# Twenty-eight address pads on TensorE, two blocks no longer split, and a second chunk handed over in thirds

## The chip, the core and the metric

The kernel runs on one core of a Trainium2 chip. The metric is the device time of one execution in microseconds (us). One core has TensorE (PE, matmuls, with its weight loads shown as PEld), VectorE (DVE), ScalarE (ACT), GpSimd (POOL) and SyncE (SP, which issues the DMAs). Each engine has a sequencer that takes instructions in program order, holds them at semaphore waits and hands them to the engine. The sequencer's own work (waits, register operations, no-operations) does not occupy the engine, but it takes the sequencer's time.

## What is computed

A gated linear attention over 4 batches, 8 heads, 768 steps and head width 48, then two MLPs over its 3072 rows of 384:

```python
for t in range(S):
    state = f[:, :, t, :, None] * state + np.einsum('bhd,bhe->bhde', k[:, :, t], v[:, :, t])
    y[:, :, t] = np.einsum('bhd,bhde->bhe', q[:, :, t], state)
...
xn = x / rms * rms_g                       # rms over the row of 384
x = (silu(xn @ w_gate) * (xn @ w_val)) @ w_out      # d_ff 1536
h = x @ w_in                               # d_ff 2048
out = np.where(h >= 1, h, np.where(h <= -1, 0, (h + 1) ** 2 / 4)) @ w_out2
```

f is the sigmoid of f_logit. All inputs are fp32.

## The kernel before

**Numbers in two parts.** Each operand of the large matmuls is split into a rounded part (`high`) and its rest (`low`), and three products are added: high*high, low*high, high*low. So a `gate` or a `value` of one slice of 128 hidden columns is 9 matmuls (3 slices of the 384 rows times 3 products), and a `project_out` is 9 more.

**Tiles and chunks.** The 3072 rows are 24 chunks of 128 rows. The attention works chunk by chunk. The first MLP works on tiles of 2, 3, 3, 4, 4, 4, 4 chunks (`SIZES`), which are 256, 384, 384 and 512 columns wide on TensorE. The second MLP works on six tiles of 512 columns in a loop, and carries no attention.

**Carried blocks.** While the first MLP works on tile i, the attention of tile i+1 (`following`) is carried along in slots: slice j of the 12 slices has the slots 3j, 3j+1 and 3j+2. On TensorE `gated_mlp` runs, for each j: `gate(i, j)`, slot 3j, `value(i, j)`, slot 3j+1, `project_out(i, j-1)`, slot 3j+2. A chunk's attention on TensorE is `attend`: 16 small matmuls of the state (`attend_state`, L485), 16 of the update (L514), 48 of the values (L525), and with `scores_next` the 16 products of the next chunk's scores (`score`, L462). In the trace each fp32 matmul of L485, L514 and L462 stands as two, so a block with scores is 144 matmuls and 144 weight loads, 288 instructions, and a block without is 224. For tiles of three chunks the blocks are due in the slots 12, 20 and 27 (`BLOCKS_3`), with a `score_alone` in slot 5; for tiles of four in the slots 7, 14, 20 and 27 (`BLOCKS_4`), with a `score_alone` in slot 1, which is after `value(i, 0)`. The block of slot 27 has no scores.

**The split.** `APART` names two blocks, (following tile 2, chunk 1) and (following tile 3, chunk 2), both due in slot 20. Their `attend_state` runs two slots sooner, in slot 18, between `gate` and `value`, and the rest in slot 20:

```python
sooner = APART.get((i, c), 0)
if sooner and slot == due - sooner:
    attend_state(begin(i) + c, c)
if slot == due:
    attend(begin(i) + c, c, scores_next=c + 1 < len(blocks), state_done=sooner > 0)
```

**The order** of every engine is written out by hand; nothing is scheduled. TensorE's program is fetched from memory in pieces of 16 KB, which are 256 instructions of 64 bytes.

**The start.** The chunks 0 and 1 form tile 0, and nothing can be carried before them. Their attention runs alone in `first_attention`. For chunk 1 the end of it is a chain over four engines: POOL makes 1/rms, DVE scales the rows with it (`normalise`, L1101), TensorE turns them in three transposes (`turn_x`, L536), ACT rounds them to `x_hi` (`round_x`, L779), DVE makes the rest `x_lo` (`rest_x`, L1126), and `gate(0, 0)` starts (L599). After that DVE splits the second weight slice (`split_wb(1)`, L1302), scales the keys of chunk 2 (`decay_k(2, 0)`, L1042, L1047 and L1050), and multiplies the gate (`use_gate(0, 0)`, L1310), for which `gate(0, 1)` waits.

Of the kernel before, what the change touches and what calls it, by code (L numbers as in the profile page):

```python
# [23 lines left out]
P = 128  # L24
# [44 lines left out]
BLOCKS_4 = 7, 14, 20, 27  # L69
APART = {(2, 1): 2, (3, 2): 2}  # L70
STAGE, STAGES = 3, 5
# [9 lines left out]
def build(nc, qkf, v, v_rows, rms_g, wb, wc, out, y_rows, kd_dram, x_dram):  # L81
    ctx = ExitStack()
    with ctx:
# [77 lines left out]
        score_ps = pair_ps[:, :, 0:2 * UP].rearrange("s r (a t) -> s r a t", a=NP // 2)  # L161
        turned_x = gate_ps, val_ps
        update_ps = pair_ps[:, :, 2 * UP:2 * UP + 2 * D]
# [6 lines left out]
        raw_loaded = sem("raw_loaded")  # L170
        raw_second_loaded = sem("raw_second_loaded")
        v_loaded = sem("v_loaded")
        v_second_loaded = sem("v_second_loaded")
# [23 lines left out]
        x_hi_ready = sem("x_hi_ready")  # L197
        x_lo_ready = sem("x_lo_ready")

        wide_ready = sem("wide_ready")  # L200
# [44 lines left out]
        def f_part(raw):  # L245
            return raw[:, QK:RW]
# [36 lines left out]
        with nc.Block() as block:  # L283
# [3 lines left out]
            def _(sp):  # L287
# [68 lines left out]
                sp.dma_start(raw[:, 0:QK], qkf[0, :, 0:QK]).then_inc(raw_loaded, 16)  # L356
                sp.dma_start(raw_second, qkf[1]).then_inc(raw_second_loaded, 16)
                load_v(0)
# [78 lines left out]
            def _(pe):  # L437
# [50 lines left out]

                def attend(n, c, scores_next=False, state_done=False):

# [16 lines left out]
                    if scores_next:  # L507
                        pe.wait_ge(qd_ready, n + 2)
                        pe.wait_ge(kd_ready, n + 2)
                    if not state_done:  # L510
                        attend_state(n, c)
                    for p in range(NP):
# [40 lines left out]
                def attend_tile(i, slot, blocks):  # L553
                    for c, due in enumerate(blocks):
                        sooner = APART.get((i, c), 0)
                        if sooner and slot == due - sooner:
                            attend_state(begin(i) + c, c)
                        if slot == due:
                            attend(begin(i) + c, c, scores_next=c + 1 < len(blocks), state_done=sooner > 0)

# [17 lines left out]
                def first_attention():  # L578

                    pe.wait_ge(f_loaded, 16)  # L580
                    keep_warm(WARM_START)
                    turn_kd(0, acc[:, 1, :])
                    score_alone(0, 0)
                    keep_warm(WARM_SCORES)
                    attend(0, 0)
                    turn_kd(1, acc[:, 1, :])
                    score_alone(1, 1)
                    turn_x(0, turned_x[0])
                    attend(1, 1)
                    keep_warm(WARM_LAST)  # L590
                    turn_x(1, turned_x[1])

# [117 lines left out]
                first_attention()  # L710
                gate(0, 0)
                gated_mlp(0, 1, second_tile)
# [13 lines left out]
            def _(act):  # L726
                def sigmoid_f(n, raw=raw):
# [3 lines left out]
                    elif n == 0:  # L731
                        act.wait_ge(f_loaded, 16)
                    elif n == 2:
                        act.wait_ge(raw_loaded, 32)
# [92 lines left out]
                def attention_4(i, slot):  # L827
# [31 lines left out]
                    elif slot == 34:  # L859
                        round_x(i, 3)  # L860

                def split_wb(j):
# [127 lines left out]
                split_wb(0)  # L990
                round_x(0, 0, turned_x[0])
                sigmoid_f(2)
                square_sum(1)
                split_wb(1)
                round_x(0, 1, turned_x[1])
                sigmoid_gate(0, 0)
# [12 lines left out]
            def _(dve):  # L1009
# [89 lines left out]
                def normalise(n):  # L1099
# [3 lines left out]
                        .then_inc(xs_ready, 1)  # L1103

                def find_least():
                    dve.wait_ge(least_ready, NCH + 1)
# [327 lines left out]
                split_wb(0)  # L1434
                rest_x(0, 0, turned_x[0])
# [343 lines left out]
```

## Time and profile before

| | us |
|---|---|
| median of 3 runs | 935.56 (935.1 to 936.46) |
| the profiled execution's own time | 936.04 |
| its span, first to last instruction | 934.3 |
| PE busy in the span | 922.6 |
| DVE busy | 555.4 |
| ACT busy | 329.3 |

The time of an execution is its span and 1.7 us around it. The profiled execution is 0.48 us over the median. TensorE's granted clock is full (2.4 GHz) in all 40 slices of the page. PE is busy for 99% of the span, and more than half of its idle time lies before 22 us. Since matmuls overlap in the pipeline and their ends are modelled, "busy" does not say that TensorE runs at its best pace: where matmuls of one form follow each other, the distance of their starts tells the pace, and the chain of waits gives it for groups.

### The profile page before, as it was taken

The page shows a single profiled execution, that of the slowest core. Times are in us where ns is not written, and L with a number is a line of the kernel's source. Part 1 is how long each engine was busy: PE and PEld are TensorE (multiplying, and loading weights), DVE is VectorE, ACT ScalarE, POOL GpSimd, SP SyncE. Part 2 cuts the span into 40 slices and gives each one's busy share as a digit, 9 for nine tenths or more (in the row PEclk, how much of TensorE's full clock was granted, in tenths as well). Part 3 has the DMA queues.
Part 4 walks back from the last instruction along what each step waited for, and adds up shares of the span by engine and source line. Part 5 has one row for each costly group of instructions (what it writes and reads, how often), then busy time and mean ns, then how long its engine had stood idle before and what let it go on. Part 6 is the DMA issues. An engine that isn't in the chain of part 4 may idle for free.

```text
span 934.3 us, 18634 instructions
## 1 busy us (share of the span) xinstructions
PE 922.6 (99%) x7498; PEld 783.5 (84%) x7498; DVE 555.4 (59%) x971; ACT 329.3 (35%) x561; POOL 15.7 (2%) x35
## 2 busy tenths in 40 slices
PE   7999999999999999999999999999999999999998
PEld 4999999998888888888888888888888888888886
DVE  7987667756746675576545555445445545555453
ACT  4653233323223222332243443343334333433433
POOL 1000000000000000000000000000000000000000
PEclk9999999999999999999999999999999999999999
DMA  9622533533332341343222200000000000000000
GB/s 316 236 70 63 160 97 95 174 94 89 117 100 74 108 149 53 95 126 108 68 71 86 64 1 0 1 34 0 10 24 0 34 0 0 34 0 0 34 1 34
DMA packets 52129, 65.84 MB, mean 70 GB/s; under 512 B 14560, under 2 KB 42976, under 8 KB 52064
## 3 DMA queue, kind: packets, MB, share of 16 engines
q1 hardware_dynamic: 51920, 64.75, 22.1%
q8 instruction: 51, 0.84, 0.4%
q10 hardware_dynamic: 144, 0.13, 0.0%
q14 instruction: 14, 0.11, 0.0%
HBM read 51.43 MB, written 13.43 MB: 69 GB/s over the span
## 4 chain that ended last, share of the span: by engine, by line
PE 97%; issue 2%; DVE 0%; POOL 0%; ACT 0%; POOLq 0%; ACTq 0%
PE gate_ps L599 16%; PE val_ps L599 16%; PE acc L675 14%; PE acc L621 11%; PE gate_ps L663 10%; PE val_ps L663 10%; PE acc L679 7%; PE acc L625 5%; PE pair_ps L462 2%; PE y_ps L485 2%; PE y_ps L525 2%; PE pair_ps L514 1%; PE acc L690 0%; PE pair_ps L445 0%; DVE low L1302 0%
## 5 line engine op out<-in xcount | busy, mean ns | idle before, releaser
L950 ACT ACTIVATE raw<-raw,columns 128x512 f32<-128x512 f32 x96 | 69.4, 723 | 155.3 <-DVE raw L1392 155.3
L675 PE MATMUL acc<-high 128*128 128x512 f32 x282 | 109.7, 389 | 0.0
L675 PE MATMUL acc<-high,low 128*128 128x512 f32 x282 | 109.7, 389 | 0.0
L621 PE MATMUL acc<-high 128*128 128x512 f32 (+2 forms) x252 | 90.0, 361 | 0.0
L621 PE MATMUL acc<-high,low 128*128 128x512 f32 (+2 forms) x252 | 89.3, 358 | 0.0
L957 ACT ACTIVATE high<-qd 128x512 fp32r<-128x512 f32 x96 | 60.7, 632 | 73.1 <-DVE qd L1397 73.1
L679 PE MATMUL acc<-low,high 128*128 128x512 f32 x282 | 79.2, 389 | 0.0
L1392 DVE TENSOR_SCALAR raw<-val_ps 128x512 f32<-128x512 f32 x48 | 33.2, 691 | 76.5 <-PE val_ps L663 76.5
L1392 DVE TENSOR_SCALAR raw<-gate_ps 128x512 f32<-128x512 f32 x48 | 33.1, 689 | 61.9 <-PE gate_ps L663 61.7
L1329 DVE TENSOR_TENSOR low<-qd,high 128x512 fp32r<-128x512 f32 x96 | 65.7, 685 | 5.7 <-ACT high L957 5.1
L599 PE MATMUL gate_ps<-high 128*128 128x512 f32 (+2 forms) x252 | 66.0, 370 | 1.5 <-issue 0.6
L599 PE MATMUL val_ps<-high 128*128 128x512 f32 (+2 forms) x252 | 64.1, 362 | 0.0
L599 PE MATMUL gate_ps<-low,high 128*128 128x512 f32 (+2 forms) x252 | 63.5, 359 | 0.5 <-issue 0.5
L599 PE MATMUL gate_ps<-high,low 128*128 128x512 f32 (+2 forms) x252 | 63.2, 359 | 0.0
L599 PE MATMUL val_ps<-high,low 128*128 128x512 f32 (+2 forms) x252 | 63.2, 359 | 0.0
L599 PE MATMUL val_ps<-low,high 128*128 128x512 f32 (+2 forms) x252 | 63.1, 358 | 0.0
L625 PE MATMUL acc<-low,high 128*128 128x512 f32 (+2 forms) x252 | 63.1, 358 | 0.0
L675 PEld LDWEIGHTS acc<-high 128*128 128x128 f32 x282 | 52.9, 188 | 11.3
L679 PEld LDWEIGHTS acc<-low,high 128*128 128x128 f32 x282 | 52.9, 188 | 11.0
L675 PEld LDWEIGHTS acc<-high,low 128*128 128x128 f32 x282 | 52.9, 188 | 10.8
L663 PE MATMUL gate_ps<-high,low 128*128 (+1 forms) x144 | 56.1, 389 | 0.0
L663 PE MATMUL gate_ps<-high 128*128 (+1 forms) x144 | 56.0, 389 | 0.0
(142 smaller groups left out, 1694.9 us busy)
## 6 DMA issues: line engine op xcount, KB each, us to landing
raw<-qkf_dram SPq DMA_DIRECT2D x22, 770.0 KB, 4.7
x_all<-wb_dram SPq DMA_DIRECT2D x12, 576.0 KB, 5.3
kd_turn_dram<-after SPq DMA_DIRECT2D x19, 256.0 KB, 2.9
kd<-kd_turn_dram SPq DMA_DIRECT2D x76, 64.0 KB, 2.4
v_sb<-v_dram SPq DMA_DIRECT2D x23, 192.0 KB, 2.9
v_early<-v_dram SPq DMA_DIRECT2D x23, 192.0 KB, 2.9
out_dram<-x_all SPq DMA_DIRECT2D x5, 768.0 KB, 3.8
x_turn_dram<-x_all SPq DMA_DIRECT2D x19, 192.0 KB, 1.9
```

What stands on the lines that cost most here:

```text
L462: mm = pe.matmul(to, kd[rows, p, keys], q, start=True, stop=True)
L485: pe.matmul(y_heads[q, :, p, :], qd[0:PR, half(n, c), p, q], wide[0:PR, p, :].rearrange("d (r e) -> d r e", r=2), start=(p == 0), stop=Fal ...
L599: mm = pe.matmul(bank[:, 0:width(i)], wb_part(w, j, part, k), x_tile(x, i, k), start=(k == 0 and x is x_hi and w is w_hi), stop=(k == KM - ...
L621: pe.matmul(acc[:, m, 0:width(i)], wb_part(w, j, 2, m), h_hi[:, j % 2, 0:width(i)], start=(j == 0 and w is w_hi), stop=False)
L625: mm = pe.matmul(acc[:, m, 0:width(i)], wb_part(w_hi, j, 2, m), h_lo[:, j % 2, 0:width(i)], start=False, stop=(j == JB - 1))
L663: mm = pe.matmul(t[:, 0:N2], wc_part(w, j, 0, k), x[:, (i + 1) % 2, :, k, :], start=(k == 0 and x is x2_hi and w is w_hi), stop=(k == KM - ...
L675: pe.matmul(acc[:, m, 0:N2], wc_part(w, j, 1, m), h2_hi[:, j % 2, :], start=(j == 0 and w is w_hi), stop=False)
L679: mm = pe.matmul(acc[:, m, 0:N2], wc_part(w_hi, j, 1, m), h2_lo[:, j % 2, :], start=False, stop=(j == JC - 1))
L950: nc.scalar.activation(act2_buf[:, j % 2, :], act2_buf[:, j % 2, :], ACT.Square, bias=half_col[:, :], scale=0.5).then_inc(square_ready, 1)
L957: nc.scalar.activation(h2_hi[:, j % 2, :], h2_buf[:, j % 2, :], ACT.Copy)\
L1329: nc.vector.tensor_tensor(h2_lo[:, j % 2, :], h2_buf[:, j % 2, :], h2_hi[:, j % 2, :].bitcast(F32), ALU.subtract).then_inc(g_lo_ready, 1)
L1392: nc.vector.tensor_scalar(act2_buf[:, j % 2, :], t[:, 0:N2], 1.0, -1.0, ALU.min, ALU.max)\
```

## The change

1. `APART` and the split of `attend` are gone: both blocks run whole in slot 20.
3. The second chunk at the start goes in thirds of 128 columns: `normalise_parts`, three transposes into three banks with a semaphore each, `round_parts`, `rest_parts`, and `first_gate`, which takes each third as it comes.
4. `decay_k(2, 0)` on DVE moves from before `gated_mlp(0, 1)` to its slot 1, which is after `use_gate(0, 0)`.
5. The load of the second chunk's inputs becomes two: first the f part, then q and k.

```diff
-APART = {(2, 1): 2, (3, 2): 2}
+LINE = 256
+BEGINS = {(1, 2): 207, (1, 3): 28, (1, 5): 208, (1, 6): 41, (2, 0): 242, (2, 1): 59, (2, 3): 242, (2, 4): 77, (2, 5): 198, (2, 6): 27, (3, 0): 207, (3, 1): 3, (3, 3): 194, (3, 4): 37, (3, 5): 174, (3, 6): 19, (4, 0): 214, (4, 1): 25, (4, 3): 209, (4, 4): 45, (4, 5): 178, (4, 6): 19, (5, 0): 221, (5, 1): 39, (5, 3): 216, (5, 4): 45, (5, 5): 178, (5, 6): 19}
...
-        turned_x = gate_ps, val_ps
+        turned_x = gate_ps
+        turned_parts = val_ps, acc[:, 1, :], acc[:, 2, :]
...
-                sp.dma_start(raw_second, qkf[1]).then_inc(raw_second_loaded, 16)
+                sp.dma_start(f_part(raw_second), qkf[1, :, QK:RW]).then_inc(f_second_loaded, 16)
+                sp.dma_start(raw_second[:, 0:QK], qkf[1, :, 0:QK]).then_inc(raw_second_loaded, 16)
...
-                    if not state_done:
-                        attend_state(n, c)
+                    attend_state(n, c)
...
-                    turn_x(1, turned_x[1])
+                    for k, bank in enumerate(turned_parts):
+                        if k < KM - 1:
+                            pe.wait_ge(xs_part_ready, k + 1)
+                        else:
+                            pe.wait_ge(xs_ready, 2)
+                        pe.transpose(bank[:, 0:P], xs[:, k * P:(k + 1) * P], ident[:, :])\
+                            .then_inc(xT_part_made if k < KM - 1 else xT_made, 1)
+
+                def first_gate():
+
+                    pe.wait_ge(w_lo_ready, 1)
+                    pe.wait_ge(gate_used, 1)
+                    for k in range(KM):
+                        if k < KM - 1:
+                            pe.wait_ge(x_hi_part_ready, k + 1)
+                        else:
+                            pe.wait_ge(x_hi_ready, 2)
+                        for w in (w_hi, w_lo):
+                            pe.matmul(gate_ps[:, 0:width(0)], wb_part(w, 0, 0, k), x_tile(x_hi, 0, k),
+                                      start=(k == 0 and w is w_hi), stop=False)
...
@@ gated_mlp, TensorE @@
+                        if (i, j) in BEGINS:
+                            pe.addr_align(LINE, BEGINS[i, j])
                         if j > 0:
                             project_out(i, j - 1)
...
+                def normalise_parts():
+                    dve.wait_ge(rstd_ready, 2)
+                    for k in range(KM):
+                        columns = slice(k * P, (k + 1) * P)
+                        nc.vector.scalar_tensor_tensor(out=xs[:, columns], in0=y_ps[:, columns], scalar=rstd[:, :],
+                                                       in1=g_rows[:, columns], op0=ALU.mult, op1=ALU.mult)\
+                            .then_inc(xs_part_ready if k < KM - 1 else xs_ready, 1)
...
-                        if o == 1 and c > 0:
+                        if o == 1 and c == 0:
+                            decay_k(n, c)
+                        elif o == 1:
                             decay_after(n, inputs)
...
-                normalise(1)
-                rest_x(0, 1, turned_x[1])
+                normalise_parts()
+                rest_parts()
                 split_wb(1)
-                decay_k(2, 0)
```

Where the pads lie, TensorE, tile 2 of the MLP, from `value(2, 0)` with the scores of slot 1 to `gate(2, 2)`, before (`pair_ps` holds the scores, `gate_ps` and `val_ps` the two products, `acc` the output):

```order
L599 MATMUL val_ps<-low,high 128x384 x3
L462 MATMUL pair_ps<-qd,kd 64x128 x2
L462 MATMUL pair_ps<-qd,kd 64x64 x4
L462 MATMUL pair_ps<-qd,kd 64x2x64 x2
L462 MATMUL pair_ps<-qd,kd 64x128 x2
L462 MATMUL pair_ps<-qd,kd 64x64 x4
L462 MATMUL pair_ps<-qd,kd 64x2x64 x2
L599 MATMUL gate_ps<-high 128x384 x3
L599 MATMUL gate_ps<-high,low 128x384 x3
L599 MATMUL gate_ps<-low,high 128x384 x3
```

The same place after, an alignment directive being the row "ISA":

```order
L630 MATMUL val_ps<-low,high 128x384 x3
L470 MATMUL pair_ps<-qd,kd 64x128 x2
L470 MATMUL pair_ps<-qd,kd 64x64 x4
L470 MATMUL pair_ps<-qd,kd 64x2x64 x2
L470 MATMUL pair_ps<-qd,kd 64x128 x2
L470 MATMUL pair_ps<-qd,kd 64x64 x4
L470 MATMUL pair_ps<-qd,kd 64x2x64 x2
L671 ISA
L630 MATMUL gate_ps<-high 128x384 x3
L630 MATMUL gate_ps<-high,low 128x384 x3
L630 MATMUL gate_ps<-low,high 128x384 x3
```

The pad (2, 0) stands behind 32 small matmuls; the pads with j > 0 stand behind the nine of a `value`. The pads (3, 0), (4, 0) and (5, 0) stand as (2, 0) does.

DVE at the start, from the second chunk's `normalise`, before:

```order
L1101 SCALAR_TENSOR_TENSOR xs<-y_ps,columns,g_rows 128x384
L1126 TENSOR_TENSOR low<-val_ps,high 128x384
L1302 TENSOR_TENSOR low<-x_all,high 128x1152
L1042 COPY whole<-after 128x4
L1047 TENSOR_TENSOR kd<-raw,after 128x2x128
L1050 TENSOR_TENSOR kd<-raw,after 128x2x2x64
L1310 TENSOR_TENSOR h_even<-gate_ps,h_even 128x256
```

and after:

```order
L1153 SCALAR_TENSOR_TENSOR xs<-y_ps,columns,g_rows 128x128 x3
L1163 TENSOR_TENSOR low<-val_ps,high 128x128
L1163 TENSOR_TENSOR low<-acc,high 128x128 x2
L1366 TENSOR_TENSOR low<-x_all,high 128x1152
L1374 TENSOR_TENSOR h_even<-gate_ps,h_even 128x256
L1086 COPY whole<-after 128x4
L1091 TENSOR_TENSOR kd<-raw,after 128x2x128
```

The two operations on 384 columns are three each on 128, and the multiplication of the gate has moved ahead of the three operations on `kd`.

## Rows read from the trace of the kernel before

**Rows 1.** The page: span, PE, the instruction queue, shares of the chain of waits.

```profile
span 934.3 us, 18634 instructions
...
PE 922.6 (99%) x7498; PEld 783.5 (84%) x7498; DVE 555.4 (59%) x971; ACT 329.3 (35%) x561; POOL 15.7 (2%) x35
...
q8 instruction: 51, 0.84, 0.4%
...
PE 97%; issue 2%; DVE 0%; POOL 0%; ACT 0%; POOLq 0%; ACTq 0%
```

**Rows 2.** Chain of waits, 91 to 113: start us, us, what.

```profile
93.49 0.34 PE pair_ps L514 x32
...
94.51 0.36 PE pair_ps L462 x4
94.87 0.18 issue
95.05 0.90 PE pair_ps L462 x21
...
103.95 1.56 PE gate_ps L599 x9
105.52 0.80 PE y_ps L485 x32
106.31 1.78 PE val_ps L599 x9
...
109.66 0.48 PE pair_ps L514 x32
...
110.81 0.88 PE pair_ps L462 x24
```

**Rows 3.** Waits by line, TensorE's timeline behind them, and a chain row.

```profile
L608 PEldq EVENT_SEMAPHORE  x1: 51/51/51, 298.7 to 298.7; - x1
...
299.27 0.96 PE L599 MATMUL gate_ps<-high 128*128 128x512 f32 x3
...
L504 PEldq EVENT_SEMAPHORE  x1: 51/51/51, 355.2 to 355.2; - x1
...
359.33 0.87 PE L485 MATMUL y_ps<-wide,qd 112*32 112x96 f32 x32
...
305.70 2.04 PE gate_ps L599 x9
```

**Rows 4.** TensorE's sequencer alone, by line: duration ns min/median/max, first to last start.

```profile
L663 PEldq ALU_OP  x3: 32/32/39, 542.4 to 543.0; - x3
...
L508 PEldq EVENT_SEMAPHORE  x1: 51/51/51, 306.6 to 306.6; - x1
...
L481 PEldq EVENT_SEMAPHORE  x1: 51/51/51, 306.9 to 306.9; - x1
```

**Rows 5.** Timeline of the start: start us, us, engine, line, operation, idle before it.

```profile
19.67 0.62 DVE L1101 SCALAR_TENSOR_TENSOR xs<-y_ps,columns,g_rows 128x384 f32<-128x384 f32 x1 [0.39 <-POOL columns L432]
...
21.51 0.59 PE L599 MATMUL gate_ps<-high 128*128 128x256 f32 x3 [0.63 <-issue]
...
21.92 1.35 DVE L1302 TENSOR_TENSOR low<-x_all,high 128x1152 fp32r<-128x1152 f32 x1
...
23.19 0.16 DVE L1042 COPY whole<-after 128x4 f32<-128x4 f32 x1
...
23.93 0.42 DVE L1310 TENSOR_TENSOR h_even<-gate_ps,h_even 128x256 f32<-128x256 f32 x1
...
24.49 0.59 PE L599 MATMUL gate_ps<-high 128*128 128x256 f32 x3 [0.59 <-DVE h_even L1310]
...
26.98 0.42 DVE L1317 TENSOR_TENSOR x_all<-val_ps,x_all 128x256 f32<-128x256 f32 x1 [0.24 <-PE val_ps L599]
...
30.27 0.68 DVE L1057 TENSOR_TENSOR qd<-raw 128x512 f32<-128x512 f32 x1
...
31.54 0.95 PE L462 MATMUL pair_ps<-qd,kd 64*64 64x128 f32 x32
```

More of the change, by code:

```diff
@@ L171, in build @@
         raw_second_loaded = sem("raw_second_loaded")
+        f_second_loaded = sem("f_second_loaded")
         v_loaded = sem("v_loaded")
@@ L198, in build @@
         x_lo_ready = sem("x_lo_ready")
+        xs_part_ready = sem("xs_part_ready")
+        xT_part_made = sem("xT_part_made")
+        x_hi_part_ready = sem("x_hi_part_ready")
+        x_lo_part_ready = sem("x_lo_part_ready")
         wide_ready = sem("wide_ready")
@@ L487, in attend_state, with attend @@
                                       start=(p == 0), stop=False, skip_group_check=True)
-                def attend(n, c, scores_next=False, state_done=False):
+                def attend(n, c, scores_next=False):
                     pe.wait_ge(scores_ready, n + 1)
@@ L554, in attend_tile @@
                     for c, due in enumerate(blocks):
-                        sooner = APART.get((i, c), 0)
-                        if sooner and slot == due - sooner:
-                            attend_state(begin(i) + c, c)
                         if slot == due:
-                            attend(begin(i) + c, c, scores_next=c + 1 < len(blocks), state_done=sooner > 0)
+                            attend(begin(i) + c, c, scores_next=c + 1 < len(blocks))
                 def attention_3(i, slot):
@@ L587, in first_attention @@
                     score_alone(1, 1)
-                    turn_x(0, turned_x[0])
+                    turn_x(0, turned_x)
                     attend(1, 1)
                     keep_warm(WARM_LAST)
-                    turn_x(1, turned_x[1])
+                    for k, bank in enumerate(turned_parts):
[17 more added lines that the diff above has]
+                    for k in range(KM):
+                        if k < KM - 1:
+                            pe.wait_ge(x_lo_part_ready, k + 1)
+                        else:
+                            pe.wait_ge(x_lo_ready, 2)
+                        mm = pe.matmul(gate_ps[:, 0:width(0)], wb_part(w_hi, 0, 0, k), x_tile(x_lo, 0, k),
+                                       start=False, stop=(k == KM - 1))
+                    mm.then_inc(gate_made, 1)
                 def project(i, j, part, bank):
@@ L710, in _ @@
                 first_attention()
-                gate(0, 0)
+                first_gate()
                 gated_mlp(0, 1, second_tile)
@@ L732, in sigmoid_f @@
                         act.wait_ge(f_loaded, 16)
+                    elif n == 1:
+                        act.wait_ge(f_second_loaded, 16)
                     elif n == 2:
@@ L860, in attention_4, with round_parts @@
                         round_x(i, 3)
+                def round_parts():
+                    for k, bank in enumerate(turned_parts):
+                        if k < KM - 1:
+                            act.wait_ge(xT_part_made, k + 1)
+                        else:
+                            act.wait_ge(xT_made, 2)
+                        nc.scalar.activation(x_chunk(x_hi, 0, 1)[:, k, :], bank[:, 0:P], ACT.Copy)\
+                            .then_inc(x_hi_part_ready if k < KM - 1 else x_hi_ready, 1)
                 def split_wb(j):
@@ L990, in _ @@
                 split_wb(0)
-                round_x(0, 0, turned_x[0])
+                round_x(0, 0, turned_x)
                 sigmoid_f(2)
@@ L994, in _ @@
                 split_wb(1)
-                round_x(0, 1, turned_x[1])
+                round_parts()
                 sigmoid_gate(0, 0)
@@ L1103, in normalise, with rest_parts @@
                         .then_inc(xs_ready, 1)
+                def normalise_parts():
+                    dve.wait_ge(rstd_ready, 2)
+                    for k in range(KM):
+                        columns = slice(k * P, (k + 1) * P)
+                        nc.vector.scalar_tensor_tensor(out=xs[:, columns], in0=y_ps[:, columns], scalar=rstd[:, :],
+                                                       in1=g_rows[:, columns], op0=ALU.mult, op1=ALU.mult)\
+                            .then_inc(xs_part_ready if k < KM - 1 else xs_ready, 1)
+                def rest_parts():
+                    for k, bank in enumerate(turned_parts):
+                        if k < KM - 1:
+                            dve.wait_ge(x_hi_part_ready, k + 1)
+                        else:
+                            dve.wait_ge(x_hi_ready, 2)
+                        nc.vector.tensor_tensor(x_chunk(x_lo, 0, 1)[:, k, :], bank[:, 0:P],
+                                                x_chunk(x_hi, 0, 1)[:, k, :].bitcast(F32), ALU.subtract)\
+                            .then_inc(x_lo_part_ready if k < KM - 1 else x_lo_ready, 1)
                 def find_least():
@@ L1434, in _ @@
                 split_wb(0)
-                rest_x(0, 0, turned_x[0])
+                rest_x(0, 0, turned_x)
                 update_state(1)
                 decay_after(2)
-                normalise(1)
-                rest_x(0, 1, turned_x[1])
+                normalise_parts()
+                rest_parts()
                 split_wb(1)
-                decay_k(2, 0)
                 gated_mlp(0, 1, split=True, attention=second_tile)
```

## The prediction

> **What bounds the kernel now.** I read the page first. PE is busy for 922.6 of 934.3 us, and the chain that ended last is TensorE for 97% and "issue" for 2% [rows 1]. So the time is TensorE's own work; DVE, at 59%, matters only where TensorE waits for it. A gain has to come from holes in TensorE's stream or from work on it that gets cheaper. The change adds no product and takes none away. I therefore compared all carried blocks in the chain of waits, to find those that take longer than their sisters. A whole block with scores takes 0.80 + 0.34 + 0.68 + 0.88 = 2.70 us (state, update, values, scores). There are twelve of these, and eleven take that. One does not: in the block that starts at 92.7 us the scores take 0.36, then comes 0.18 of "issue", then 0.90, together 1.44 us where the sisters take 0.88 [rows 2]. No semaphore stands inside those scores. The instruction queue moved 51 pieces of 16 KB [rows 1], one per 256 instructions, and counted from the first such piece the hole lies where a new piece begins: the block starts 23 places into one piece and needs the next one 233 instructions later. So I read the hole as a late fetch: 1.44 - 0.88 = 0.56 us.
>
> **The split.** A split block pays twice for going from large matmuls to small and back. Its state takes 0.80, and the `val_ps` behind it 1.78 where nine matmuls of this width take 1.56; its update takes 0.48 where a whole block's takes 0.34 [rows 2]. That is 0.22 + 0.14 = 0.36 us for each split, 0.72 for both, and it comes back if the whole blocks run without a hole. Counting instructions, without pads these two blocks would start at places 205 and 243 of a piece; with them at 63 and 49. All pads together put the fourteen blocks with scores at 41 to 119, so that the next piece is needed 137 to 215 instructions into the block and the fetch begins well ahead of it. In the trace of before blocks at 47, 63, 97, 101 and 135 had no hole. I take 0.56 + 0.72 = 1.28 us; the bounds are 0.2 (holes of 0.56 in two blocks) and 1.3.
>
> **The start.** From the second chunk's `normalise` (19.67) to `gate(0, 0)` (21.51) four operations follow each other, and DVE reaches `split_wb(1)` at 21.92 [rows 5]. On DVE 384 columns took 0.62 us and 256 took 0.42 [rows 5], so 128 take about 0.3. In thirds, the first passes four operations in 4 x 0.3 = 1.2 us and two more follow at 0.3 each: DVE is through at 19.67 + 1.8 = 21.5, 0.45 sooner. `gate(0, 1)` starts at 24.49, when `use_gate`, begun at 23.93, is done. It loses that 0.45, and the `decay_k` ahead of it, 23.93 - 23.19 = 0.74 [rows 5]: 1.19 us in all. Does TensorE keep this? DVE still has to do `decay_k`, one place later, and DVE is nearly full until 50 us. The next thing that TensorE takes from it is `qd` for the scores: done at 30.27 + 0.68 = 30.95, used at 31.54 [rows 5], a margin of 0.59. DVE comes 0.45 sooner, and the 0.24 that it idled at 26.98 for TensorE [rows 5] goes too. So TensorE may come up to 0.59 + 0.45 + 0.24 = 1.28 us sooner, and its 1.19 fits. I take 1.2, with the bounds 0.45 (DVE's shift alone) and 1.5. The load cut in two adds one issue on SP; no operation of chunk 0 or 1 waits for it on this path, since DVE reaches the second chunk only after the first. I cost it at nothing, and at most at one more DMA issue, some 0.4 us.
>
> **The pads.** Their length follows from the table. From one pad's place to the next, for example (3, 5) at 174 to (3, 6) at 19, the distance is 101 places modulo 256. Between them stand a `project_out`, a `gate` with one wait and a `value`, 18 + 19 + 18 = 55 instructions. So the pad (3, 6) has 46 no-operations. In this way the pads of tile 1 have about 24 (this one rests on where I put the first piece), 22, 34 and 34; of tile 2 36, 36, 36, 36, 30, 30; of tile 3 15, 15, 44, 44, 46, 46; of tile 4 30, 30, 37, 37, 42, 42; of tile 5 37, 37, 30, 30, 42, 42. That is some 960 no-operations, nearly four pieces more to fetch.
>
> What covers them is the sequencer's lead over TensorE. Where it stands behind large matmuls, its wait at 355.2 (0.05 long) comes 4.1 us before the matmul behind it at 359.33: it is 36 instructions ahead, twice the 2.04 us of nine matmuls [rows 3]. At 384 columns the same lead is 2 x 1.56 = 3.1 us [rows 2]. Behind a block of scores the lead is as many instructions but they are small: the wait at 298.7 ends 0.54 us before the `gate_ps` at 299.27 [rows 3]. The pads (2, 0), (3, 0), (4, 0) and (5, 0), of 36, 15, 30 and 37, stand exactly there. All others stand behind a `value` with the long lead.
>
> What a no-operation takes, no row shows. The nearest below is a matmul instruction: 288 of them pass in 2.70 us, 9 ns each at most, and so 37 take 0.3 and all hide. The nearest above are the sequencer's waits, four between 306.6 and 306.9, 0.1 us apart [rows 4]. The nearest in kind is a register instruction, 32 ns by its own duration [rows 4]. A no-operation has no semaphore to read and no register to write, so I take the duration, 33 ns. Then 36 x 0.033 - 0.54 = 0.65, 15 gives nothing, 30 gives 0.45, 37 gives 0.68: 1.8 us of idle TensorE, and nothing for the 24 long-lead pads (46 x 0.033 = 1.5 of 4.1).
>
> The skill weighs against this. The Trainium skill, page "TensorE: Matmul & The Clock Gate", section "Wait — 56ns, not 53.3ns?", says that matmuls go to the engine without the sequencer's microcode, and that the microcode needs some 62 ns for one where it must. No row here shows a no-operation. As an estimate from that page, 118 x 0.062 - 4 x 0.54 is 5.2 us, and the whole would come out 2.7 us slower.
>
> **Sum.** Against the profiled execution: 936.04 - 0.56 - 0.72 - 1.2 + 1.8 = 935.4 us. The median lies 0.48 under that execution, so 934.9 us.
>
> **The rivals.**
>
> *No-operations are nearly free* (9 ns or so, passed like matmuls, 0.3 us for 37). Then only the gain stands: 935.56 - 2.5 = 933.1 us. For it: a hardware stream passes 9 ns instructions here. Against it: every recorded instruction of the sequencer alone lasts 32 ns or more [rows 4].
>
> *No-operations cost more than their cover.* The place is the four pads behind the scores, the price 118c - 2.16 us for c over 36 ns. From c = 40 ns it eats the gain of 2.5, and from 56 ns the change is over 0.2% slower. At 60 ns, between the register instruction and the waits, it is 4.9, which gives 938.0 us. At 98 ns, the distance of waits, it is 9.4, and the pads of 34 to 46 outrun the long lead too (36 x 0.098 = 3.5 of 3.1, 46 x 0.098 = 4.5 of 4.1; 3.1 us over all of them): 945.6. For it: the starts of the sequencer's own instructions lie 0.1 us apart [rows 4]. Against it: part of that distance is the work of a wait.
>
> *The places do nothing, or the hole is not a fetch.* Then holes of 0.56 us stay in one to three blocks and the pads still cost 1.8: 935.5 to 936.6. The Trainium skill, page "Runtime: NRT & Kernel Launch", section "Instruction fetch mechanics", calls a crossing "mostly hidden"; by the trace, with one hole in twelve blocks, that agrees.
>
> **How the numbers follow.** About 0.2% (1.87 us) is what a measurement of this kernel can tell from no change. I give 0.40 to the middle case (c from 23 to 55 ns, the third rival included), which is the forecast; 0.35 to nearly free no-operations, faster by over 0.2%; 0.25 to costly ones, slower by over 0.2%. The range goes from the cheap case with the start's upper bound, 932.6, to c = 75 ns (6.7 us of idle, 4.2 slower), 940.0. The middle case by itself spans 933.7 to 937.4.
>
> **What would show it.** In the profile after, the block with scores at about 92 us should take 2.70 like all others, and so should the two that were split. `gate(0, 1)` should start near 23.3. Ahead of `gate(i, 1)` of the tiles 2 to 5, behind the scores, TensorE should idle for 0.65, 0, 0.45 and 0.68 us; each of these divided out gives c, and a wait at L608 now stands right before that gate. If nothing is idle there, the first rival is right; if about 1.7, 0.4, 1.3 and 1.7, the second. I am wrong on the start if DVE's `qd` comes later than TensorE wants it, and wrong on the fetch if a hole stands in any block that a pad has placed.

## The result, and the profile after

The changed kernel took 940.82 us in the median where the kernel before took 936.0: ratio 1.0055, 95% interval 1.0045 to 1.0065. That is 4.8 us slower. The profiled execution of after took 940.57 us at full clock. The forecast was 934.9 us with a range up to 940.0. The rival that came true is the second: no-operations that cost more than their cover.

The page of after, to be held against [rows 1], and TensorE's waits (engine, line, releaser: us in total, times, the longest):

```profile
span 938.8 us, 19605 instructions
...
PE 922.2 (98%) x7498; PEld 784.2 (84%) x7498; DVE 556.3 (59%) x975; ACT 329.5 (35%) x563; POOL 15.2 (2%) x35
...
q8 instruction: 55, 0.90, 0.4%
```

```profile
PE gate_ps L630 <- issue: 6.4, 4, 2.1
...
PE y_ps L493 <- issue: 1.7, 1, 1.7
```

TensorE works as long as before (922.2 against 922.6 us), yet the span is 4.5 us longer. It stands still at four gates for 6.4 us and once in the start for 1.7. The four gates are `gate(i, 1)` of tiles 2 to 5, behind the scores and a pad. The chain of waits shows the first (start us, us, what):

```profile
139.43 1.56 PE val_ps L630 x9
140.99 0.88 PE pair_ps L470 x24
141.87 2.06 issue
143.93 1.80 PE gate_ps L630 x9
```

The sequencer's own record of the pads (duration ns min/median/max, first and last start), all of them and then those between 387 and 392.4 us:

```profile
L671 PEldq NOP  x964: 13/13/13, 81.4 to 429.2; - x193
```

```profile
L671 PEldq NOP  x69: 13/13/13, 387.0 to 392.4; - x69
```

There are 964 of them, and the four behind scores have the 36, 15, 30 and 37 that the prediction counted. Each lasts 13 ns. But 69 starts from 387.0 to 392.4 us are 5.4 / 68 = 79 ns apart, with a gate's own instructions between two pads. The duration, which is what I had priced by, isn't the price.

The other half of the prediction came true. The block at 92.5 us has no hole any more, to be held against [rows 2]:

```profile
92.54 0.80 PE y_ps L493 x32
93.34 0.34 PE pair_ps L521 x32
93.68 0.68 PE y_ps L532 x32
94.36 0.88 PE pair_ps L470 x24
```

I followed how far the n-th matmul of after starts behind or ahead of the n-th of before. The four gates add 6.5 us, another 0.16 is lost in `project_out` behind the pad (2, 3), and 0.1 behind the block at 166 us, where start_only and old_start, which run no filler, lose it too. The two splits give 0.7 back, the hole at 95 us 0.56, and a second hole at 156.9 us, which I had overlooked, 0.8. Its row in the chain of waits of before:

```profile
156.88 0.51 issue
```

The start gives 0.14. That is 4.6 us, and the profiled executions differ by 4.5.

### The profile page after: what moved, and what is told of

The parts are those of the page before. It is cut to its first block, busy times and chain, and to the rows that moved or that the text cites. A ratio compares the mean times of both kernels' runs of the same rounds, so it can differ in the third digit from the quotient of the medians.

```text
span 938.8 us, 19605 instructions
## 1 busy us (share of the span) xinstructions
PE 922.2 (98%) x7498; PEld 784.2 (84%) x7498; DVE 556.3 (59%) x975; ACT 329.5 (35%) x563; POOL 15.2 (2%) x35
## 4 chain that ended last, share of the span: by engine, by line
PE 97%; issue 1%; DVE 1%; DMA 0%; ACT 0%; DVEq 0%; ACTq 0%
PE gate_ps L630 16%; PE val_ps L630 16%; PE acc L708 14%; PE acc L652 11%; PE gate_ps L696 10%; PE val_ps L696 10%; PE acc L712 7%; PE acc L656 5%; PE pair_ps L470 2%; PE y_ps L493 2%; PE y_ps L532 2%; PE pair_ps L521 1%; PE acc L723 0%; DMA raw<-qkf_dram 0%; PE acc L579 0%
```

## Experiments

A median is given with that of before from the same chip, and in brackets their ratio and its 95% interval. Where the profiled execution matters it is named.

### Where the 4.8 us are: the pads taken out, and moved

*no_pads* leaves out the two lines that make the pads:

```
-                        if (i, j) in BEGINS:
-                            pe.addr_align(LINE, BEGINS[i, j])
```

> The kernel after without any of its 28 pads; thirds, split load and unsplit blocks stay. Theory (a no-operation takes 75 ns of the sequencer, 964 of them, of which 6.7 us lie behind the scores of tiles 2 to 5 and 0.3 us behind other pads of tile 2): the time falls by 7.0 us and gets back 0.6 us for the block at 92 us, whose place is again 23, and up to 1.2 us for two holes like it at the new places 205 and 243: 933.8 to 935.6 us. Idle before the gate (2,1), (3,1), (4,1), (5,1) under 0.1 us each. Rival (the pads are hidden and the start, with its load in two, is what costs 4.8 us): 940 us or more.

Measured: 936.65 us against 935.64 (1.0007, 0.9998 to 1.0016). The four idles are gone, so the start, with its load in two, isn't what costs. But the kernel is 1.1 us later than the theory's upper figure, because TensorE stands still elsewhere. Chain of waits, 110 to 113 and 180 to 182 us:

```profile
110.26 1.78 PE gate_ps L630 x9
112.05 1.16 issue
113.21 1.34 PE val_ps L630 x6
```

```profile
179.81 0.81 PE pair_ps L470 x18
180.62 0.54 issue
181.16 0.56 PE pair_ps L470 x8
```

Held against the same matmuls of branch_pads (below), the first delays the stream by 1.5 us and the second by 1.0. The first stands behind the block at place 205, the second in the block at place 243. No semaphore and no no-operation is there. The hole in the block at place 23, which the theory expected back, didn't come.

*pads_ahead* puts the same no-operations of (2, 0) to (5, 0) in front of the scores (their table entries are 66 lower, the number of instructions of the scores):

```
                         value(i, j)
+                        if j == 0 and (i, j) in BEGINS:
+                            pe.addr_align(LINE, BEGINS[i, j])
                         if following is not None:
                             attention(following, 3 * j + 1)
-                        if (i, j) in BEGINS:
+                        if j > 0 and (i, j) in BEGINS:
```

> The four pads (2,0) to (5,0) stand ahead of the scores instead of behind them, with the same 36, 15, 30 and 37 no-operations, so that all else lies in the same places of its pieces. Theory (75 ns each, hidden by the nine or more matmuls that are queued ahead, 3.1 to 4.1 us, against 2.7, 1.1, 2.25 and 2.8 us): the 6.7 us of idle before the gates (i,1) go, 934.1 us. Rival (the idle comes from where those gates lie in their pieces, that is from fetching, not from the count of no-operations): 940.8 us as after, since the places are the same.

Measured: 934.05 us against 935.64 (0.9987, 0.9978 to 0.9996), so 1.6 us under before. It is 6.8 under after's 940.8, or 6.4 if each is held against before on its own chip. Count, places and fetched pieces are those of after; only what is queued ahead of the four pads has changed:

```profile
139.99 0.88 PE pair_ps L470 x23
140.87 1.76 PE gate_ps L630 x9
142.63 1.56 PE val_ps L630 x9
144.20 0.48 issue
144.68 1.28 PE acc L652 x6
```

This settles the main cause: fetching is not what holds the gates back. The 0.48 at 144.20 stands behind the next pad, (2, 1). A kernel with branches for pads and the same places has nothing there (below), so it comes from the 2 x 36 no-operations in quick succession, which together outrun the lead: the last no-operation of that pad starts at 144.50, the wait behind it at 144.57, and TensorE goes on at 144.68. In after all four gates likewise start 0.18 us behind the last no-operation.

*branch_pads* is after with one branch over each filler:

```
-                            pe.addr_align(LINE, BEGINS[i, j])
+                            pe.addr_align(LINE, BEGINS[i, j], max_nops=0)
```

> Each pad is one branch over the filler instead of the filler run through; all places are the same as in after. Theory (75 ns is the price of a no-operation in the sequencer, so one instruction costs one): the 6.7 us go, 934.1 us. Rival (a taken branch makes the engine fetch the piece anew, 1 to 2 us each as the holes at 16.2 and 94.9 us show, 28 times, of which 0.5 to 4.1 us of queued matmuls hide most behind the values): idle of 0.5 to 1.5 us at each of the four places behind scores, 936 to 940 us.

Measured: 933.42 us against 935.64 (0.9978, 0.9969 to 0.9987). Behind none of the four scores is anything idle: in tile 2 they take their 0.88 us from 141.17, and the gate starts at 142.05. The pads in the sequencer's record:

```profile
L671 PEldq COMPARE_BRANCH  x28: 163/173/307, 81.6 to 419.5; - x28
```

A branch lasts 173 ns, more than ten times a no-operation's 13, and is still by far the cheaper way over 15 to 46 places: at the four pads behind scores the next record of the sequencer, a wait, starts 0.23 us behind the branch's start, the price of three no-operations. The Trainium skill, page "Runtime: NRT & Kernel Launch", section "Instruction fetch mechanics", warns that a taken branch stalls when its target isn't in the window already fetched. No run here shows such a stall. All targets here lie up to 46 places ahead, and TensorE stood still behind none of the 28.

### What a no-operation costs

*count_sweep* keeps eight pads of chosen lengths:

```
-BEGINS = {(1, 2): 207, ...}
+BEGINS = {(2, 0): 100, (2, 3): 88, (3, 0): 222, (3, 3): 196, (4, 0): 110, (4, 3): 118, (5, 0): 92, (5, 3): 140}
```

> After with eight pads instead of 28: behind the scores of tiles 2 to 5 stand 8, 24, 60 and 120 no-operations, behind the value blocks j = 3 of these tiles 60, 46, 80 and 120. Theory (75 ns each in a row, less the time of what is queued ahead, 0.54 us of scores, 3.1 us of a value in tile 2 and 4.1 us in the others): idle of 0.06, 1.26, 3.96 and 8.46 us behind the scores, and of 1.4, 0, 1.9 and 4.9 us behind the values, 21.9 us in all and near 958 us. Rival (a no-operation costs 13 ns and each pad has a fixed price of 2 us, a new fetch for instance): 2 us at each whatever the count, near 945 us.

Measured, one execution: 968.44 us, 10 above the theory. The no-operations first, behind the scores of tiles 2 to 5:

```profile
L671 PEldq NOP  x8: 13/13/13, 142.5 to 143.0; - x8
...
L671 PEldq NOP  x120: 13/13/13, 397.3 to 406.3; - x120
```

```profile
215.11 0.88 PE pair_ps L470 x24
215.99 1.19 issue
217.17 2.29 PE gate_ps L630 x9
...
397.09 0.88 PE pair_ps L470 x24
397.97 8.47 issue
406.44 3.75 PE gate_ps L630 x8
```

Between them stood 24 and 60. From the first to the last of 120 there are 9.0 us: 9.0 / 119 = 75.6 ns each. The idles give the same: (8.47 - 1.19) / 96 = 75.8 ns, proportional to the count, with no fixed price; so the rival falls. The lead comes out too: 24 x 0.0756 - 1.19 = 0.62 us, where I had 0.54. Behind the values, 46 left nothing idle, 80 left 1.8 us and 120 left 5.0 (expected 0, 1.9 and 4.9); 60 at 384 columns left 1.95 where 1.4 was expected. So the idle was sized rightly, some 22 us in all. The rest of the time is in the next section.

### The clock after an idle

Behind the idle of 8.47 us eight matmuls take 3.75 us, where nine of that width took 2.29 behind the idle of 1.19. The table by stretch (PEclk is the granted clock):

```profile
301.00:302.40 1.40, 1.40 (x30) 0.97 (x32) 0.16 (x1) 1.39 (x4) 0.00 (x0) 1.00 0.43 127
...
306.57:309.20 2.63, 2.63 (x6) 2.10 (x7) 0.00 (x0) 0.00 (x0) 0.00 (x0) 0.51 0.00 0
...
406.44:409.30 2.86, 2.86 (x7) 2.31 (x8) 0.00 (x0) 0.00 (x0) 0.00 (x0) 0.50 0.00 0
```

Columns: window, its length, busy time and instructions of PE, PEld, DVE, ACT and POOL, PEclk, DMA share, GB/s. The clock was at its full level (2.4 GHz) ahead of the idle of 3.8 us and at 0.5 (1.2 GHz) behind it. Held against the same matmuls of no_pads, the stream lost more than the idle itself behind four of the idles: another 1.6 us behind the 3.8, 1.9 behind the 1.8, 2.9 behind the 8.5 and 3.1 behind the 5.0. That is 9.5 us in all and nearly all that the theory lacked. At each of the four the granted clock fell to 0.5. It did not fall behind 1.19 us, nor behind the 1.95 at 160 us, where only 0.2 more was lost.

*after_again* is the kernel after once more, to see whether this explains its scatter.

> The kernel after once more. Theory (its four idles of 2.1, 0.6, 1.7 and 2.2 us stand in every run; what differs between its runs is the hole before attend(1), 0 to 1.2 us, and whether the clock falls to its lower level after an idle of about 2 us, 1.3 to 1.5 us each time): runs between 939.3 and 942.5 us, those with a mean clock of 1.0 below 940.7, and each 0.002 of the mean clock some 1.5 us more. Rival (a run is longer for another reason, and the clock has no part in it): no relation between time and clock.

Measured: 940.61 us at a mean clock of 1.0, 941.63 and 942.37 at 0.998, 942.25 and 942.56 at 0.996 (median 942.25 against 935.7; 1.0064, 1.005 to 1.0078). Its profile, at 0.996, shows the fall twice, behind the idles of 2.06 and 2.13 us:

```profile
142.80:144.30 1.50, 1.50 (x9) 1.50 (x10) 0.95 (x2) 0.00 (x0) 0.00 (x0) 0.99 0.04 11
144.40:147.20 2.80, 2.80 (x11) 2.80 (x10) 0.56 (x1) 0.49 (x1) 0.00 (x0) 0.50 0.00 0
```

```profile
387.67 2.13 issue
389.80 3.89 PE gate_ps L630 x9
```

The gate at 389.8 took 3.89 us; in the first profile of after, behind the same idle, the same nine took 2.32. So an idle of 2.1 us costs its own length always and in some runs 1.5 us more. In one_load (below) the clock fell to 0.5 behind the first idle of 2.06 us and not behind the one of 2.13. The clock orders the runs only roughly (0.998 spans 0.7 us), since the start scatters too: the profile of after_again has no hole there, gained 1.2 us on the first profile of after, lost 3.2 to the clock, and is 2.0 us longer.

### The start

*start_only* has the new start alone (the thirds, the load in two, `decay_k` one place later); splits as before, no pads.

> Before with the start of after alone (second chunk in thirds, its load in two); both splits stay and there are no pads. Theory (the start gains 1.2 us where the fetch of the piece for attend(1) is not late, and loses most of it again where it is; the hole of 0.56 us at 95 us comes and goes with the timing of its fetch): 934.4 to 935.6 us, gate (0,1) at 23.3 us with a hole before attend(1) of 0.5 us, at 24.3 us with one of 1.3 us. Rival (the new start costs time whatever the fetch does): 936 us or more.

Measured: 934.22 us against 935.7 (0.9982, 0.9973 to 0.9991), 1.5 us gained. Not all of this is the start: in the profile the start gives 1.0 (`gate(0, 1)` at 23.50 instead of 24.49, still 1.0 ahead at 90 us, so DVE's later operations do not take it back), the hole at 95 us, which didn't come, gives 0.55, and 0.4 are lost again at 156 and 167 us. `gate(0, 1)` stands at 23.50 us in its profile and in pads_ahead at 23.34, where the prediction put it:

```profile
23.34 1.31 PE gate_ps L630 x9
```

In after it stands at 24.35, because TensorE had stood still before attend(1):

```profile
15.19 0.97 DVE scores L1132
16.16 1.35 issue
17.52 0.86 PE y_ps L493 x32
...
24.35 0.71 PE gate_ps L630 x4
```

*one_load* joins the second chunk's two loads again:

```
-                sp.dma_start(f_part(raw_second), qkf[1, :, QK:RW]).then_inc(f_second_loaded, 16)
-                sp.dma_start(raw_second[:, 0:QK], qkf[1, :, 0:QK]).then_inc(raw_second_loaded, 16)
+                sp.dma_start(raw_second, qkf[1]).then_inc(raw_second_loaded, 16)
...
-                        act.wait_ge(f_second_loaded, 16)
+                        act.wait_ge(raw_second_loaded, 16)
```

> The second chunk's 770 KB come as one load again, all else is after. Theory (the load in two pushes the first fetch of TensorE's instructions from 13.5 to 15.4 us and so makes the hole of 1.35 us at 16.2 us): the hole goes, gate (0,1) starts 1 to 1.4 us earlier, near 23.1 us, and the time is 939.4 to 939.8 us. Rival (the fetch waits for whatever data stream stands there): hole and time as in after, 940.8 us.

Measured: 941.43 us against 935.64 (1.0054, 1.0041 to 1.0067). The hole is gone from its profile, but DVE's scores of the second chunk end at 16.74 us instead of 16.15, `gate(0, 1)` starts at 24.15, and the time is no better. start_only and after_again have the load in two and no hole either. So the split doesn't make the hole, and my theory that a late fetch fills it had to be looked at again. Of the semaphores that attend(1) waits for, the load of the second chunk's v was the latest: its 32nd and last increment came at 17.43 us in after, 0.09 before TensorE went on, and at 15.50 in before, 0.4 before the scores were done. The view of the DMAs says the same in the mean (the last number: us from issue to landing, before and then after):

```profile
x_all<-v_dram SPq DMA_DIRECT2D x2, 192.0 KB, 5.3
```

```profile
x_all<-v_dram SPq DMA_DIRECT2D x2, 192.0 KB, 6.5
```

*v_sooner* is few_branches (below) with this load issued before the wait for `qd` instead of behind it; *few_branches_2* is its partner on the same chip:

```
                 load_wb(0)
+                for part, x in enumerate(v_second):
+                    sp.dma_start(x, v[1, :, 0, part * DM:(part + 1) * DM]).then_inc(v_second_loaded, 16)
                 sp.wait_ge(qd_ready, 1)
                 load_raw(2)
-                for part, x in enumerate(v_second):
-                    sp.dma_start(x, v[1, :, 0, part * DM:(part + 1) * DM]).then_inc(v_second_loaded, 16)
```

> The kernel with branches in tiles 1 and 2, and the two loads of the second chunk's v issued before the wait for qd, near 5 us, instead of behind it at 9. Theory (what stands still before attend(1) in after's profile, 16.16 to 17.52 us, is the last part of this load, which landed at 17.43 there and at 15.50 in before; DVE's scores, done near 15.9, come later than it in 9 of 13 profiles): the load lands near 12 us, attend(1) starts 0.06 us behind the scores in every run, and the median falls by 0.1 to 0.5 us, with the scatter of the runs at full clock under 0.5 us. Rival (attend(1) waits for the fetch of its instructions, whose packet also comes late): a hole of 0.5 us or more before attend(1) stays in some runs and the time is that of the kernel without this edit.

> The kernel with branches in tiles 1 and 2 once more, beside the one with the sooner load: 932.7 to 934.4 us as before it, 933.1 in the median. By the theory its profile has attend(1) start within 0.1 us of the later of the two, the landing of the load of v and the end of the scores; by the rival it starts 1.2 to 1.5 us behind the landing of the fetched piece.

Measured: v_sooner 932.76 us (932.65 to 933.35) against 936.01 (0.9968, 0.9957 to 0.9979), the partner 933.14 (0.9972, 0.9962 to 0.9982), so the two are told apart only weakly in the median; one run of the partner took 935.46 at a clock of 0.998. In v_sooner's profile the load landed at 13.09, attend(1) started 0.06 behind the scores, and `gate(0, 1)` at 23.20. In the partner's it landed at 16.37 and attend(1) started at 16.46, 0.09 behind it and 1.64 behind the fetched piece. The rival is out for this hole. Over the 14 profiles with the load in its old place it landed between 15.17 and 17.43 us, and in five it came later than the scores, all five of kernels with the new start. In all five attend(1) starts 0.09 us behind the landing. Three profiles with one load have 15.5 to 16.0. Whether one more load ahead of it in the queue pushes it back, these numbers suggest and don't prove.

A second hole in the start has another cause. In the profiles of branch_pads, no_pads and place_sweep TensorE stands still inside attend(1), behind 24 of the 32 matmuls of the state, for 1.09, 0.47 and 0.78 us. The chain of branch_pads:

```profile
16.38 0.70 PE y_ps L493 x24
17.09 1.09 issue
18.17 0.37 PE y_ps L493 x8
```

Counted in the trace, attend(1) begins at place 207, so its 25th matmul is the first of a new piece. In these three the packet of the first fetched piece landed at 16.66, 16.25 and 15.75 us, and that matmul starts 1.3 to 1.5 us later. So a late fetch does cost time in the start, but at another place than the theory of one_load had it; `gate(0, 1)` stands at 24.51 in branch_pads, which has both holes, and at 23.20 in v_sooner, which has neither.

### The places

*old_start* is the start of before with the unsplit blocks and the branches (branch_pads without the edits of the start).

> The start of before, with unsplit blocks and the places of after reached by branches over the pads. Theory (places and unsplit blocks gain 0.72 us for the splits, 0.56 and 0.5 us for the two holes at 95 and 157 us, 1.8 us in all; the branches cost nothing that shows): 933.8 us. Rival (most of what the branches gain over before, 2.2 us, is the start): 935 us or more.

Measured: 934.62 us against 935.7 (0.9984, 0.9975 to 0.9993): 1.1 us gained of the expected 1.8. Its profile has no hole in a block or behind one. It gains 1.9 us on the profile of before behind `gate(0, 1)`, as expected, but reaches `gate(0, 1)` 0.5 us later (24.99), because DVE's scores were done 0.5 us later; whether the medians lack their 0.7 us for the same reason is not shown.

*place_sweep* sends the nine long blocks carried in tiles 3 to 5 to other places, all by branches: 243, 0 and 12 in tile 3, 23, 33 and 200 in tile 4, 215, 230 and 150 in tile 5:

```
-BEGINS = {(1, 2): 207, (1, 3): 28, ..., (5, 6): 19}
+BEGINS = {(1, 2): 207, ..., (2, 6): 27, (3, 1): 183, (3, 4): 234, (3, 6): 246, (4, 1): 219, (4, 4): 11, (4, 6): 178, (5, 1): 155, (5, 4): 208, (5, 6): 128}
...
-                            pe.addr_align(LINE, BEGINS[i, j])
+                            pe.addr_align(LINE, BEGINS[i, j], max_nops=0)
```

> As the kernel with branches over the pads, but the three long blocks of each of the tiles 3, 4 and 5 begin at the places 243, 0, 12, then 23, 33, 200, then 215, 230, 150 of a piece of 256. Theory (a hole comes where a block of 288 small instructions needs two pieces soon after one another, or the next piece soon after its fetch began: 0.5 to 1.0 us at 243 and 230, which touch three pieces, at 23, and none at 150): 1.5 to 3 us more than with branches over the pads, 935 to 936.5 us, with the blocks of 2.70 us for the pieces that are in time. Rival (the place means nothing, the holes come at random): all nine blocks take 2.70 us, 933.4 us.

Measured, one execution: 935.35 us. Neither the blocks that touch three pieces (243, 230) nor the one at 23 have a hole, though the block at 243 in no_pads had one. All nine take 2.70 us. Two holes came, in the large matmuls behind the blocks at 200 and 215:

```profile
344.22 0.46 PE val_ps L630 x2
344.68 0.87 issue
345.55 1.55 PE val_ps L630 x6
```

```profile
396.18 1.12 PE acc L652 x4
397.31 1.08 issue
398.39 0.63 PE acc L652 x2
```

So the theory named the wrong places. The rival is right on the nine blocks and wrong on the time. Behind a block at 200, 205 or 215 a piece ends 24, 19 or 9 instructions after the block, that is 12, 9 or 4 matmuls, and that is where the holes stand. Nearly all of the piece before was small instructions, so the next fetch probably has the least time there. The hole at 157 us is of the same kind: in before, start_only and no_pads its block lies at 189, in count_sweep at 197, and the piece ends 35 or 27 instructions behind it. But blocks at 197 and 211 of the wider tiles 3 and 5 had no hole in other profiles: the place makes a hole possible, and the packet's time seems to decide. In the holes that I read so, the first late matmul starts 1.3 to 1.6 us after the packet of an instruction piece has landed (again in the holes of start_only, tile2_branches and count_sweep): landed 93.45 and resumed 95.05, 156.02 and 157.39 (before), 111.81 and 113.21 (no_pads), 344.17 and 345.55, 396.98 and 398.39 (place_sweep). At 95 us in before the packet landed 0.75 us after its block had begun; in start_only, at the same place, 0.2 us after, and no hole came.

*few_branches* and *tile2_branches* are branch_pads with a table for tiles 1 and 2, and for tile 2 alone:

```
-BEGINS = {(1, 2): 207, (1, 3): 28, ..., (5, 6): 19}
+BEGINS = {(1, 2): 207, (1, 3): 28, (1, 5): 208, (1, 6): 41, (2, 0): 242, (2, 1): 59, (2, 3): 242, (2, 4): 77, (2, 5): 198, (2, 6): 27}
```

> Thirds, unsplit blocks, and branches over pads in tiles 1 and 2 alone; none in tiles 3 to 5, whose blocks lie where they fall. Theory (the holes that pads remove are those at 112, 157 and 180 us, in tiles 1 and 2; no hole was seen in tiles 3 to 5 without pads): the time of the 28 branches, 933.4 us, or up to 0.3 us less; all nine long blocks of tiles 3 to 5 take 2.70 us. Rival (the places in tiles 3 to 5 matter, above all 235 and 17): a hole of 0.5 to 1.3 us there, 934 to 935 us.

> As the one with branches in tiles 1 and 2, but without those of tile 1, so that its two long blocks lie at the places 23 and 205 as in the kernel without pads. Theory (the piece of the block at 205 ends where the next is not yet there, 0.95 us at 112 us in two kernels with that place): 0.9 to 1.0 us more than with tile 1's, 934.4 us. Rival (such holes come and go with the run): within 0.3 us of the other.

Measured: 933.1 us against 935.7 (0.9979, 0.997 to 0.9988) and 934.76 (0.999, 0.9981 to 0.9999). Without the branches of tile 1 the block at 205 is back, and with it a hole of 1.1 us before `val_ps` in the profile, which delays the stream by 1.35 us. The spans of the profiles differ by 1.1 us, since the start of tile2_branches was 0.3 sooner; the medians differ by 1.7, more than the theory had.

The hole behind place 205 stood in no_pads, count_sweep and tile2_branches, in each kernel that has a whole block there. The one at 157 us stood in the four kernels with a block at 189 or 197 in tile 2, and in no other. In these profiles the two go with the layout. The hole at 95 us does not: start_only and no_pads have the same place 23 and none, count_sweep has 0.25 us. And tiles 3 to 5 need no pads: few_branches has no hole there. With the sooner load it is the fastest kernel of the study, 3.2 us under before.

## Why the prediction was wrong

**The pads: the step that failed.** The count (118 behind scores, about 960 in all), the four places and the lead (0.54 us, measured 0.62) were right. The price wasn't: "I take the duration, 33 ns", and a register instruction's duration at that. The no-operation lasts 13 ns and takes 75.6 ns from start to start. With it the prediction's own formula, 118c - 2.16, gives 6.8 us against 6.4 in the waits and 6.5 in the stream, instead of 1.8. The row that came nearer stood in [rows 4]: waits 0.1 us apart that last 51 ns. I had used it as a bound and then preferred a duration, with the argument that a no-operation has nothing to read or write. The sequencer's time per instruction isn't in its duration. The Trainium skill, page "TensorE: Matmul & The Clock Gate", section "Wait — 56ns, not 53.3ns?", has some 62 ns for a matmul that goes through the sequencer's microcode. The no-operation measured 75.6, and my estimate of 5.2 us of idle from that page was closer than the 1.8 of the sum.

**The range.** It ended at 940.0 with c = 75 ns, nearly the true price. (Its own terms give 932.8 to 939.8, 0.2 less wide at either end.) Two things that no term had led beyond it. The start kept only 0.14 of its 1.2 us in the profiled execution, which took 940.57 at full clock. And idles of 2.1 us cost up to 1.6 more in some runs by the clock: the four of eight runs with a mean clock of 0.998 or less took 941.07 us and more. No row of before could have warned of the second: its page shows the clock at its full level throughout.

**The long-lead pads.** Right: 46 x 0.0756 = 3.5 us fits in 4.1, and 36 x 0.0756 = 2.7 in 3.1; only 0.16 us was lost there.

**The hole at 95 us.** Rightly read as a late fetch, but costed as if the place made it; it comes with some runs. Before itself had a block at place 25, at 256.6 us, without a hole, which the list of blocks left out. The hole at 156.9 us, 0.8 us and bound to the layout, I had missed: I compared only blocks of small matmuls with each other, and this one stands between large ones. The unsplit blocks have no hole at 63 and 49; without pads their holes cost 1.5 and 1.0 us at 205 and 243, where the lower bound had 0.56 each.

**The split.** Right: 0.7 us for both.

**The start.** The mechanism and its size are right: `gate(0, 1)` stands at 23.2 to 23.7 in the profiles with no hole before or inside attend(1), 0.8 to 1.3 us sooner than in before (one_load, at 24.15, had its scores late). The step that failed in after's profile is the load: "no operation of chunk 0 or 1 waits for it on this path". I had looked at the loads of q, k and f alone; attend(1) waits for v, which stands behind them in the same queue and landed 1.9 us later than in before. That left 0.14 of 1.2 us. Whether the split caused it is open. No term had the late fetch inside attend(1) either.

**The rivals.** Each idle is somewhat above the second rival's figures (2.06 us where it had 1.7). It had 0.25; with the rows that I had, it deserved most.

## What to carry to other kernels

Price an instruction of the sequencer by the distance from its start to the next one's start, not by its duration; and put filler only behind enough queued large matmuls, never behind a run of small ones. Over the 15 to 46 places here a branch was the cheaper filler. Before any block is aligned, look where the time "issue" stands and which load could be behind it: of 28 pads here 18 had nothing to remove, and the start waited for v.

## What the runs showed of the hardware that I had not expected

- A no-operation on TensorE's sequencer: 13 ns long, 75.6 ns from one to the next; a taken branch over 15 to 46 places: 173 ns long, 0.23 us to the next wait behind the scores, with no idle of TensorE behind it.
- An idle of 2.1 us in a stream at full clock was followed by some 3 us at 0.5 of it in three of six cases (both of after_again, one after 1.5 us of work and one at once, and the first of one_load) and not in the others. Idles of 3.8 us and more were followed by it each time (three of three), and so was one of 1.8 us; those of 1.2 and 1.95 us were not.
- In the holes read as late fetches, the first matmul of the new piece of 256 instructions started 1.3 to 1.6 us after the piece's packet had landed. In the start, next to data loads that fill the DMA engines (share 1.0 from 13.0 to 15.4 us in after), the packet starts up to 2.5 us later in one run than in another (13.2 to 15.7 us).
- The page puts a wait for a load under "issue" where the load's queue isn't told: the 1.35 us before attend(1) looked just like a late fetch.
